# Attention scores as unsplit fp32 products in the four quarters of TensorE

**Profile.** One profiled execution on the slowest core, in us unless ns is written; L12 is line 12 of the kernel. 1 busy time (PEld: TensorE's weight loads), 2 busy tenths in 40 slices (PEclk: granted clock), 3 DMA queues, 4 the chain that ended last, 5 costly groups with the idle time before them and its releaser, 6 DMA issues.

```text
span 683.5 us, 11924 instructions
## 1 busy us (share of the span) xinstructions
PE 653.8 (96%) x4692; PEld 580.7 (85%) x4692; DVE 454.2 (66%) x878; ACT 309.0 (45%) x531; POOL 232.2 (34%) x187
## 2 busy tenths in 40 slices
PE   5889899999999999899999999999899999999997
PEld 5666576766667567899999999999899999999996
DVE  4567677776777671953343336665888888888886
ACT  3456566565656673521121113334644454445443
POOL 2756556565755466960000003665300000000000
PEclk8589999999999999999999999999999999999999
DMA  8653556546365113440000001343000010001001
GB/s 246 192 140 88 160 129 170 144 113 174 77 171 129 44 62 125 149 159 1 1 0 1 1 1 34 128 135 106 0 1 1 2 46 1 1 1 48 0 1 47
DMA packets 17624, 51.76 MB, mean 76 GB/s; under 512 B 2208, under 2 KB 3744, under 8 KB 17568
## 3 DMA queue, kind: packets, MB, share of 16 engines
q1 hardware_dynamic: 17568, 51.00, 25.9%
HBM read 32.11 MB, written 2.36 MB: 50 GB/s over the span
## 4 chain that ended last, share of the span: by engine, by line
PE 81%; DVE 6%; DMA 5%; POOL 2%; issue 2%; SPq 2%; ACT 1%; ACTq 0%; DVEq 0%
PE ps L740 29%; PE ps L770 28%; PE ps L682 12%; PE ps L713 8%; DMA q_st<-q_raw 5%; PE ps L695 4%; DVE prob L528 2%; SPq L250 2%; POOL q_raw L319 1%; POOL prob L338 1%; DVE pT_wide L535 1%; DMA k_raw<-in_k_dram 1%; DVE numer L593 1%; DVE g_lo L599 0%; DVE numer L591 0%
## 5 line engine op out<-in xcount | busy, mean ns | idle before, releaser
L770 PE MATMUL ps<-g_hi,w_st 128*128 128x384 f32 x768 | 213.0, 338 | 7.2 <-DVE x_lo L621 2.9
L740 PE MATMUL ps<-x_hi,w_st 128*128 128x384 f32 x768 | 213.6, 339 | 0.0
L770 PEld LDWEIGHTS ps<-g_hi,w_st 128*128 128x128 f32 x768 | 141.7, 190 | 8.7 <-issue 3.1
L528 DVE TENSOR_SCALAR_CACHE_REDUCE prob<-ps 128x1152 f32<-128x1152 f32 x72 | 97.8, 1358 | 69.8 <-PE ps L682 69.8
L740 PEld LDWEIGHTS ps<-x_hi,w_st 128*128 128x128 f32 x768 | 141.0, 188 | 1.5 <-issue 0.9
L344 POOL TENSOR_TENSOR w_st<-w_raw,w_st 128x512 fp32r<-128x512 f32 x64 | 88.6, 1410 | 149.7 <-ACT w_st L418 149.7
L682 PEld LDWEIGHTS ps<-k_st,q_st 128*128 128x128 f32 x480 | 86.9, 201 | 51.6 <-issue 27.6
L740 PE MATMUL ps<-x_lo,w_st 128*128 128x384 f32 x384 | 130.1, 339 | 0.0
L770 PE MATMUL ps<-g_lo,w_st 128*128 128x384 f32 x384 | 129.5, 337 | 0.0
L682 PE MATMUL ps<-k_st,q_st 128*128 128x384 f32 x480 | 111.0, 372 | 17.5 <-DMA q_st<-q_raw 7.7
L338 POOL TENSOR_SCALAR prob<-prob,recip 128x1152 f32<-128x1152 f32 x72 | 88.5, 1229 | 88.8 <-DVE recip L545 88.8
(11 more groups left out here) (54 smaller groups left out, 599.5 us busy)
## 6 DMA issues: line engine op xcount, KB each, us to landing
w_raw<-in_w_dram SPq DMA_DIRECT2D x32, 512.0 KB, 3.3
q_st<-q_raw SPq DMA_DIRECT2D x28, 288.0 KB, 4.4
v_all<-in_v_dram SPq DMA_DIRECT2D x16, 288.0 KB, 5.7
q_raw<-in_q_dram SPq DMA_DIRECT2D x7, 576.0 KB, 5.2
k_raw<-in_k_dram SPq DMA_DIRECT2D x7, 576.0 KB, 5.9
k_st<-k_hi SPq DMA_DIRECT2D x14, 288.0 KB, 4.8
k_st<-k_raw SPq DMA_DIRECT2D x14, 288.0 KB, 5.3
out_dram<-y_out SPq DMA_DIRECT2D x12, 192.0 KB, 2.0
```

Of the source, the lines that this page charges most:

```text
L528: dve.tensor_scalar(prob[:, s, :].rearrange("p (c n) -> p c n", c=3), score_banks(), -QSCALE, None, ALU.mult, ALU.min, accum_out=negmax[:, ...
L740: last = pe.matmul(up_bank(u), w_slot(a, ft, kt * P, kt * P + P), (x_hi, x_lo)[b][:, kt, tokens(bk)], start=(kt == 0 and n == 0), stop=(kt ...
L770: last = pe.matmul(down_bank(dt), w_slot(a, ft, DM + dt * P, DM + dt * P + P), (g_hi, g_lo)[b][:, u % NG, :], start=(ft == 0 and n == 0), ...
```

**Timings so far.**

- three runs: 680.51, 680.52, 687.36 us (median 680.52)
- profiled execution: 685.24 us, span 683.5 us
- granted TensorE clock, mean: 0.975 of full speed
- TensorE matmul busy in the span: 653.8 us (96%)
- VectorE, ScalarE, GpSimd busy: 454.2, 309.0, 232.2 us
- TensorE busy, 100 to 200 us (attention): 96.03 of 100 us
- VectorE, ScalarE, GpSimd busy, 100 to 200 us: 71.82, 59.88, 61.02 us
- DMA share, 100 to 200 us: 0.56

**Task.**

```python
q_pool = q.reshape(B, H, S // 2, 2, D).mean(axis=3)
scores = np.matmul(q_pool, k.transpose(0, 1, 3, 2)) / np.sqrt(D)
attn = np.exp(scores - np.max(scores, axis=-1, keepdims=True))
attn = attn / (np.sum(attn, axis=-1, keepdims=True) + 1e-09)
x = np.matmul(attn, v)            # -> [1152, 512]
h = x @ w_in;  x = np.maximum(0.01 * h, h) @ w_out        # layer 1
h = x @ w_in2; x = (h * np.tanh(softplus(h))) @ w_out2    # layer 2
```

**Patch.** Each product of scores takes unsplit fp32 operands with 64 rows of contraction and 64 query rows: row half of TensorE = half of the keys, column half = half of the tile's query rows. So a tile has four quarters with two products of 288 keys each, in four banks. The keys lie in the memory as [two heads][128 = 2 halves x 64, 576], the queries are loaded into both row halves. The tile of both heads no longer takes twice the products. The transposes of a tile are one fill in three banks (eight key blocks of each row half in a bank of its own, the ninth of both in the third); VectorE copies one bank, ScalarE the second and the ninth block. The transposes come four steps after the scores instead of three and stand ahead of values and scores in a step. The values are copied out of their bank by VectorE into x_sum, and the split of x is made from there by ScalarE and GpSimd. The last values part of a pair is made one step later, at the start of the next pair but one.

```diff
-    PIECE = S // 3
+    PIECE = HK // 2
-    FIRST_W, EARLY = 2, 7
+    FIRST_W, EARLY = 3, 6
+    LATE = 4
...
-        k_raw = sb(attn, "k_raw", [P, S])
-        k_hi = sb(attn, "k_hi", [P, S])
-        k_st = sb(attn, "k_st", [P, KS, S], F32R)
-        q_st = sb(attn, "q_st", [P, 2, 2, QW], F32R)
+        k_all = sb(attn, "k_all", [P, 2, 2, HK])
+        q_sum = sb(attn, "q_sum", [P, 2, 2, NQ])
+        x_sum = sb(attn, "x_sum", [P, 2, NQ])
...
         def score_banks():
-            return ps[:, 0:3, 0:PIECE]
+            return ps[:, 0:4, 0:PIECE]
...
+        def half_bank(h):
+            return ps[:, 4 + h, :].rearrange("p (t n) -> p t n", t=KT - 1)
+        def ninth_bank():
+            return ps[:, 6, 0:P]
...
-        VALUES = [(0, 0, 2), (0, 2, 3), (0, 3, 5), (0, 5, 6), (0, 6, 8), (0, 8, 9), (1, 0, 3), (1, 3, 6), (1, 6, 9)]
+        VALUES = [(1, 6, 9, 2), (0, 0, 2, 1), (0, 2, 3, 1), (0, 3, 5, 1), (0, 5, 6, 1), (0, 6, 8, 1), (0, 8, 9, 1),
+                  (1, 0, 3, 1), (1, 3, 6, 1)]
...
+            def load_k(n, hh):
+                if n >= 2:
+                    sp.wait_ge(scores_ready, PT * (n - 2) + (8, PT)[hh])
+                sp.dma_start(k_all[:, n % 2, hh, :], k[n, hh]).then_inc(k_in[2 * (n % 2) + hh], 16)
+            def load_q(n, hh):
+                if n:
+                    sp.wait_ge(q_summed[hh], n + 1 - hh)
+                for half in range(2):
+                    sp.dma_start(q_raw[half * D:half * D + D, hh, :, :], q[n, hh * D:hh * D + D])\
+                        .then_inc(q_in[2 * hh + half], 16)
...
+            for n in range(2, NPAIR):
+                for hh in range(2):
+                    load_q(n, hh)
+                for hh in range(2):
+                    load_k(n, hh)
+                for hh in range(2):
+                    load_v(2 * n + hh)
...
-                    if t == 0:
-                        hi_of_k(n + 1)
-                    if t == 1:
-                        lo_of_k(n + 1, 0)
-                    if t == 2:
-                        lo_of_k(n + 1, 1)
-                    if t == 4:
-                        sum_q(n + 1)
-                    if t == 5:
-                        hi_of_q(n + 1)
-                    if t == 6:
-                        lo_of_q(n + 1)
+                    if t in (1, 3):
+                        sum_q(n + 1, t // 2)
+                if t == 4 and n >= 2:
+                    lo_of_x(n - 2)
...
+            def copy_of_last(tile):
+                act.wait_ge(p_filled, tile + 1)
+                if groups_over(tile):
+                    act.wait_ge(pv_done, groups_over(tile))
+                act.copy(half_at(tile, 1)[:, 0:KT - 1, :], half_bank(1)).then_inc(last_copied, 1)
+                ninth = ninth_bank().rearrange("p (h n) -> p h n", h=2) if tile % PT == 7 else ninth_bank()
+                act.copy(ninth_at(tile), ninth).then_inc(last_copied, 1)
...
-                for bank in range(3):
-                    c = bank * PIECE
-                    todo = [(slot, col, part) for slot, col in parts for part in range(2)]
-                    for i, (slot, col, part) in enumerate(todo):
-                        last = pe.matmul(ps[:, bank, 0:PIECE], q_st[:, n % 2, part, col:col + P],
-                                         k_st[:, slot, c:c + PIECE], start=(i == 0), stop=(i == len(todo) - 1))
+                for piece in range(2):
+                    keys = slice(piece * PIECE, piece * PIECE + PIECE)
+                    for i, (hh, col) in enumerate(halves):
+                        for half in range(2):
+                            r = slice(half * D, half * D + D)
+                            last = pe.matmul(ps[i * D:i * D + D, 2 * half + piece, 0:PIECE], q_sum[r, n % 2, hh, col:col + D],
+                                             k_all[r, n % 2, hh, keys], start=True, stop=True)
                 last.then_inc(scores_ready, 1)
...
+                todo = [(KT - 1, 0)] + [(kt, h) for kt in range(KT - 1) for h in range(2)] + [(KT - 1, 1)]
+                for kt, h in todo:
+                    r = slice(h * D, h * D + D)
+                    to = half_bank(h)[:, kt, :] if kt < KT - 1 else ninth_bank()[:, r]
+                    if kt == KT - 1 and h == 1:
+                        pe.wait_ge(ninth_begun, tile + 1)
+                    last = pe.transpose(to, prob[r, tile % NS, kt * P:kt * P + P], ident[r, r])
...
             for step in range(STEPS):
-                if step < TILES:
-                    scores(step)
-                if 0 <= step - 3 < TILES:
-                    for fill in fills_at(step - 3):
-                        transpose(fill)
+                if 0 <= step - LATE < TILES:
+                    transpose(step - LATE)
                 if step == STEPS - 1:
                     up(LAG - 1)
                 if values_at(step) is not None:
                     values(*values_at(step))
+                if step < TILES:
+                    scores(step)
```

More of the change, by code:

```diff
@@ L14, in attention_two_mlps @@
 def attention_two_mlps(nc, q, k, v, w, out):
-    NPAIR, _, S = k.shape
+    NPAIR, _, _, HK = k.shape
+    S = 2 * HK
     D = P // 2
@@ L50, in attention_two_mlps @@
     UNITS = 2 * NM
-    assert NPAIR == 8 and KT == 9 and PIECE == 384 and NF == 16 and NB == 3 and FW == 2 * DM
+    assert NPAIR == 8 and KT == 9 and PIECE == 288 and NF == 16 and NB == 3 and FW == 2 * DM
     with ExitStack() as whole:
@@ L97, in attention_two_mlps @@
         denom = sb(whole, "denom", [P, BLK])
[L99 to L104, removed]
+        consts, ident_zero, ident_ready = sem("consts"), sem("ident_zero"), sem("ident_ready")
+        k_in, q_in, v_in = [sem(f"k_in{j}") for j in range(4)], [sem(f"q_in{j}") for j in range(4)], [sem(f"v_in{j}") for j in range(4)]
         w_in = [sem(f"w_in{j}") for j in range(NR)]
[L106 to L109, removed]
+        q_summed = [sem("q_summed0"), sem("q_summed1")]
         scores_ready, max_done, exp_done = sem("scores_ready"), sem("max_done"), sem("exp_done")
         sum_guarded, recip_done, norm_done = sem("sum_guarded"), sem("recip_done"), sem("norm_done")
-        p_filled, five_copied, four_copied = sem("p_filled"), sem("five_copied"), sem("four_copied")
-        pv_done = sem("pv_done")
+        p_filled, first_copied, last_copied = sem("p_filled"), sem("first_copied"), sem("last_copied")
+        pv_done, x_added, ninth_begun = sem("pv_done"), sem("x_added"), sem("ninth_begun")
         x_hi_done, x_lo_done = sem("x_hi_done"), sem("x_lo_done")
@@ L125, in score_banks, with half_at, ninth_at @@
         def score_banks():
-            return ps[:, 0:3, 0:PIECE]
[L128 to L139, removed]
+            return ps[:, 0:4, 0:PIECE]
+        def half_at(tile, h):
+            pair, t = divmod(tile, PT)
             if t < 6:
-                c = t % 3 * P
-                return pT_wide[:, keys, pair % 2, t // 3, c:c + P].rearrange("p t (h n) -> p h t n", h=2)
+                c = t % 3 * P + h * D
+                return pT_wide[:, :, pair % 2, t // 3, c:c + D]
             if t == 7:
-                return pT_narrow[:, keys, :, P:P + D].rearrange("p t h n -> p h t n")
-            return pT_narrow[:, keys, (t - 6) // 2, 0:P].rearrange("p t (h n) -> p h t n", h=2)
+                return pT_narrow[:, :, h, P:P + D]
+            return pT_narrow[:, :, (t - 6) // 2, h * D:h * D + D]
+        def ninth_at(tile):
+            pair, t = divmod(tile, PT)
+            if t < 6:
+                return pT_wide[:, KT - 1, pair % 2, t // 3, t % 3 * P:t % 3 * P + P]
+            if t == 7:
+                return pT_narrow[:, KT - 1, :, P:P + D]
+            return pT_narrow[:, KT - 1, (t - 6) // 2, 0:P]
+        def half_bank(h):
+            return ps[:, 4 + h, :].rearrange("p (t n) -> p t n", t=KT - 1)
+        def ninth_bank():
+            return ps[:, 6, 0:P]
         def groups_over(tile):
@@ L150, in groups_over @@
             return max(2 * pair - 3, 0) if t < 6 else 2 * pair
[L152 to L157, removed]
         def group(g):
             return g // 2, g % 2 * WIDE, (WIDE, NARROW)[g % 2]
-        VALUES = [(0, 0, 2), (0, 2, 3), (0, 3, 5), (0, 5, 6), (0, 6, 8), (0, 8, 9), (1, 0, 3), (1, 3, 6), (1, 6, 9)]
-        LAST_VALUES = [(0, 0, 3), (0, 3, 6), (0, 6, 9), (1, 0, 9)]
+        VALUES = [(1, 6, 9, 2), (0, 0, 2, 1), (0, 2, 3, 1), (0, 3, 5, 1), (0, 5, 6, 1), (0, 6, 8, 1), (0, 8, 9, 1),
+                  (1, 0, 3, 1), (1, 3, 6, 1)]
+        LAST_VALUES = [(1, 6, 9, 2), (0, 0, 3, 1), (0, 3, 6, 1), (0, 6, 9, 1), (1, 0, 9, 1)]
         STEPS = TILES + len(LAST_VALUES)
         def values_at(step):
[L170 to L173, removed]
+            part, a, b, late = VALUES[step % PT] if step < TILES else LAST_VALUES[step - TILES]
+            pair = min(step // PT, NPAIR) - late
+            return (2 * pair + part, a, b) if pair >= 0 else None
         def group_ended(step):
-            made = values_at(step) if PT <= step < STEPS else None
```

(155 more changed lines are left out.)

135 lines of the change are left out of this document (36 added, 99 removed).

**After the run.** The edit saved 4.6% of the run time.

The changed kernel takes 651.36 us (median of four runs, 651.05 to 652.03) against 681.91 us for the kernel before beside it: a ratio of 0.9539, 95% interval 0.9483 to 0.9595. It is faster by 30.6 us, where 20.5 us was forecast.

A forecast was written before the change was run, and what follows sets the result against it. TensorE was taken to set the pace in attention, with the row maximum as floor under short steps: 680.5 - 12 (shorter scores) - 7.7 - 2.5 (waits for q) + 2 (new costs) = about 660 us, range 648 to 682.

The forecast's parts named there:

- That TensorE sets the pace: Attention stage: one tile's scores, transposes and part of the values product follow each other on TensorE with almost no gap.
- The time of the products in quarters: Scores of each tile: with all four quarters together 0.92 us, with the switch 1.14 us, 0.12 us less in 64 tiles.
- the foretold way to the other side: Scores: only column halves overlap, so a tile streams 1.84 us, 66 us more, about 726 us; slower by over 1%: 0.15.
- I keep 12 of these 17 us: Attention tiles: of 17 us saved on scores only 12 count, for the row maximum's floor and more weight loads to hide.
- The 7.7 us of waiting for the moved q: Attention scores: TensorE's waiting for the moved q goes, as splits and moves of q and k vanish; 7.7 us less.
- The 2.5 us at the first scores: Start of attention: TensorE's wait for the first split q goes; 2.5 us less.
- The 2 us charged: Attention: 2 us added for one three-bank fill both copies empty, a second ScalarE copy, and GpSimd q sums awaiting late loads.
- The two dense layers stay as they are: Dense layers: no change, so no term in the sum.

**Why the prediction held, and where it was off.**

The main cause of the 30.6 us: TensorE set the pace of most of the attention before and after, and it does less there. Its scores take 1.13 us of every tile instead of 1.26, or instead of 2.31 in the eight tiles with rows of both heads, and it no longer waits about 1.1 us per pair for a q moved by DMA. That is 3.2 us of each settled pair of heads, nine tiles (29.99 to 26.80 us). The change also made the transposes one fill, moved them a step later and reordered TensorE's work; none of this was tried by itself, but the shorter scores and the vanished wait make 3.3 us by the trace, so nothing of the time is left over for them. Whether the gain would come without them is open.

- **That TensorE sets the pace** was right for six of nine steps. In a settled pair after the change it shows as busy for 26.80 of 26.80 us, but the ends of products are modelled, and in the three short steps the next scores start 0.06 us after the row maximum ends, before and after the change: there VectorE's row maximum releases them.
- **The time of the products in quarters**, foretold as 1.14 us per tile from the fp32 values product at 0.61 us per 384 columns and two halves, was measured as 1.13 us. It needs all four quarters: with the same sixteen records on two quarters the scores took 2.14 us and the kernel 745.3 us, slower than before. So the foretold way to the other side, row halves that don't overlap and about 726 us, was a real danger. The order in the program doesn't matter: with the row halves one after the other the scores took 1.15 us and the kernel 654.0 us. The Trainium skill ("TensorEngine Tiling (Array Packing)", Key Properties) states that different tiles of the array can load weights and multiply in parallel; by that rule, the trace agrees, with 1.13 us on four quarters and 2.14 us on two. The Trainium skill's page "TensorE: Matmul & The Clock Gate" (The mechanism) tells of a reorder window 64 deep in which weight loads are pulled ahead, while the products themselves keep the program's order. With the second part the trace doesn't agree: with the four products of one row half ahead of the four of the other, products still started four at a time (148.66 to 148.69 us), where the run on two quarters starts two at a time, so products of the second row half ran beside queued ones of the first.
- **The step that failed is "I keep 12 of these 17 us"**, with the row maximum as a floor under the short steps. The term is 8 x 1.18 + 64 x 0.13 = 17.8 us by the traces, and but for the 1 us told below all of it came. A floor is there, but it is no fixed time. It is the loop of a tile's scores and its row maximum, which frees the banks for the next, so it gets shorter with the scores: the short step went from 2.79 us (170.22 - 167.43) to 2.69 us (148.07 - 145.38), and steps in the first pair that only wait for the row maximum went from 2.78 us (old kernel, longer warm-up) to 2.69 us. Making the products of the both-heads tile twice put 0.97 us back per pair, 27.77 us instead of 26.80, so nothing of this tile's saving was hidden either.
- **The 7.7 us of waiting for the moved q** were right: with the splits of q one step earlier in the old kernel this wait vanished, pairs took 1.0 us less, and the kernel's ratio to the old one was 0.9857, about 9.8 us. The 2.5 us at the first scores came as 2.2 us.
- **The 2 us charged** for the single fill, the second ScalarE copy and the late sums of q weren't found as a wait in the changed kernel's profile; only 0.12 us a pair was given back there, about 1 us in all. But the wait is real: in the run with the both-heads products made twice, TensorE stood 1.25 and 1.18 us for a normalisation that came behind a late sum of q on GpSimd, 2.4 us. So the changed kernel sits close to it, and that its profile shows none is in part luck.
- **"The two dense layers stay as they are"** was right of the work and wrong of the time in the two profiles: they took 3.0 us less, at a granted clock of 1.00 where the old kernel's profile shows 0.79 (274 to 282 us) and 0.83 (478 to 488 us). The changed kernel with a shorter warm-up had such drops in its profiled run, and two of its four runs had a mean clock of 0.984, 654.5 and 654.8 us, against 0.992 and 0.995 and 650.9 and 650.5 us, so these 3.0 us are not shown to be an effect of the change.
- **The clock in the first pair** had no term. From 24 to 38 us TensorE was at 1.2 GHz before and at 2.4 GHz after. By estimate this is worth about 4.5 us, what is left of the 6.6 us by which the first twelve tiles were shorter when their shorter steps are taken off. It is not the gap of 2.5 us ahead of the first scores: putting such a gap into the changed kernel left the ratio at 0.954. Nor is it to be had by the clock alone: with a longer warm-up the old kernel was back at 2.4 GHz at about 25 us, but then waited 2.81 us for the moved q, and its first twelve tiles took only 1.1 us less.

By the traces: 17.8 + 7.7 + 2.2 - 1 + 4.5 + 3.0 = 34.2 us, for 34.1 us between the two spans. The 4.5 us is what the other terms leave over, so the sum is no test of it. The medians differ by 30.6 us, as the old kernel's profiled run, at 685.2 us, was 3.3 us above its median of 681.9 us. The forecast of 660 us came out 8.6 us too high: of that the floor under the short steps makes about 6 us (17.8 against 12). The rest can't be split by the medians, as the clock's part changes from run to run; it had no term, and that it fell on the side of the gain was luck.

**What to carry to other kernels.**

Where a loop of two engines looks like a floor, take the shortened work out of the floor too before subtracting less than the whole saving. Scores as fp32 products with 64 rows of contraction and 64 columns of weights cost no more time here than the split fp32r ones (1.13 us a tile against 1.26), if all four quarters are given work, and they save the splits, their moves and the second set of products for a tile that straddles two heads. A short wait at the end of a long chain of preparation (split, then move) is often to be had by an earlier slot alone: one step earlier gave the old kernel 1.0 us a pair, about a third of what this change brought per pair.

**What was not expected of the hardware.**

- The order of score products in the program made 0.02 us of difference in 1.13 us, even with eight records for one row half ahead of the first for the other; the number of quarters in use made 1.01 us.
- TensorE's clock at the start came back to 2.4 GHz at about 38 us in the old kernel (and in the old kernel with the splits of q earlier), by 24 us in the changed one, and only at about 78 us with two of the quarters in use, although TensorE was busy for 23.61 of the 24 us before that. Which property of the work this hangs on was not settled.
- The same program with a mean clock of 0.984 instead of 0.992 to 0.995 took 4 us longer.
- In the old kernel with the longer warm-up the clock fell again right behind a wait of 2.81 us (0.57 from 42 to 46 us).
